# Warm-up products on TensorE, masks by tiles, and a new order between a mixed matrix and its output weights

## The diff under test

The change touches five places. TensorE gets products of `ones` and `ident` before the first scores (6), after those of step 0 (1) and after those of step 1 (8), and more products of `idle_products`, placed otherwise, beside the hidden products. VectorE builds the biases of the first tile and applies them before it builds the wide masks, and it makes later biases a step later. ScalarE takes the mix before `w_out`, converts the first part of `w_out` in two column halves, and takes the copy of `m3` over from VectorE. VectorE takes both low parts of the mix first and makes low parts of `w_out` by halves. Both engines take blocks of values ahead of parts of the weights, and split the combinations of the first half one at a time within the preparation of the first paired group.

```diff
--- before.py
+++ after.py
@@ -540,24 +540,22 @@
                 own(dve.tensor_scalar(drop0[:, :], col[:, :], ng, masked, ALU.is_ge, ALU.mult))
                 own(dve.scalar_tensor_tensor(drop0[:, :], rel0[:, :], nl, drop0[:, :], ALU.is_ge, ALU.mult))
                 own(dve.tensor_scalar(dist0[:, :], rel0[:, :], nl, None, ALU.min))
-                own(dve.tensor_scalar(drop[:, at_g], col[:, 0:GLOB], ng, masked, ALU.is_ge, ALU.mult))
-                own(dve.scalar_tensor_tensor(drop[:, :], rel[:, :], nl, drop[:, :], ALU.is_ge, ALU.mult))
-                own(dve.tensor_scalar(dist[:, :], rel[:, :], nl, None, ALU.min))
-
-                def make_bias(h):
+
+                def make_bias0(h):
 
                     slope = 2.0 ** (-8.0 * (h + 1) / HEADS)
                     dve.scalar_tensor_tensor(bias0_of(h), dist0[:, :], -slope / SCALE, drop0[:, :], ALU.mult, ALU.add)\
                         .then_inc(masks_ready, 1)
+
+                def make_bias(h):
+
+                    slope = 2.0 ** (-8.0 * (h + 1) / HEADS)
                     dve.scalar_tensor_tensor(bias_of(h), dist[:, :], -slope / SCALE, drop[:, :], ALU.mult, ALU.add)\
                         .then_inc(masks_ready, 1)
 
-                for h in range(2):
-                    make_bias(h)
-
-                def bias_scores(b, v):
+                def bias_scores(b, v, tiles=(0, 1)):
                     p, i0 = divmod(2 * v, TILES)
-                    for m in range(2):
+                    for m in tiles:
                         w = k_cols(i0 + m)[1]
                         if m == 0:
                             dve.wait_ge(scores_ready, b * STEPS + (v + 1))
@@ -662,12 +660,24 @@
                     if prev and s == MAX_STEP:
                         slot_maxima(b - 1)
 
-                for s in range(STEPS):
-
-                    dve.wait_ge(masks_ready, 2 * min(s + 2, HEADS))
+                for h in range(2):
+                    make_bias0(h)
+                dve.wait_ge(masks_ready, 2)
+                bias_scores(0, 0, (0,))
+                own(dve.tensor_scalar(drop[:, at_g], col[:, 0:GLOB], ng, masked, ALU.is_ge, ALU.mult))
+                own(dve.scalar_tensor_tensor(drop[:, :], rel[:, :], nl, drop[:, :], ALU.is_ge, ALU.mult))
+                own(dve.tensor_scalar(dist[:, :], rel[:, :], nl, None, ALU.min))
+                for h in range(2):
+                    make_bias(h)
+                dve.wait_ge(masks_ready, 4)
+                bias_scores(0, 0, (1,))
+                recips(0, 0)
+                for s in range(1, STEPS):
+                    dve.wait_ge(masks_ready, 2 * min(s + 1, HEADS))
                     step(0, s, False)
-                    if s + 2 < HEADS:
-                        make_bias(s + 2)
+                    if s + 1 < HEADS:
+                        make_bias0(s + 1)
+                        make_bias(s + 1)
                 for b in range(1, BATCH):
                     for s in range(STEPS):
                         step(b, s, True)
@@ -849,8 +859,16 @@
                 n = 2 * u + c
                 fs = slice(4 * n, 4 * n + 4)
                 dve.wait_ge(t_made, 4 * c + MADE[(2, 3)[u]])
-                dve.wait_ge(wo_hi_done, 2 * c + u + 1)
+                dve.wait_ge(wo_hi_done, 2 * c + u + 2)
                 dve.tensor_tensor(wo_lo[:, fs, :], wo_raw[:, fs, :], wo_hi[:, fs, :].bitcast(F32), ALU.subtract)\
+                    .then_inc(wo_lo_done, 1)
+
+            def wo_low_first(half):
+
+                cols = slice(half * HD, half * HD + HD)
+                dve.wait_ge(t_made, MADE[(0, 2)[half]])
+                dve.wait_ge(wo_hi_done, half + 1)
+                dve.tensor_tensor(wo_lo[:, 0:4, cols], wo_raw[:, 0:4, cols], wo_hi[:, 0:4, cols].bitcast(F32), ALU.subtract)\
                     .then_inc(wo_lo_done, 1)
 
             def t_low(c, js=range(4)):
@@ -869,10 +887,12 @@
                 dve.wait_ge(mid_act, act_at[f"mix_gh_{h}"])
                 mark(dve.tensor_tensor(mix_gl[:, h, :], bank[2 * h][:, 0:CH], mix_gh[:, h, :].bitcast(F32), ALU.subtract), f"mix_gl_{h}")
 
+            mix_low(0)
+            mix_low(1)
             combine(0, (0,))
-            mix_low(0)
+            wo_low_first(0)
             combine(0, (2,))
-            mix_low(1)
+            wo_low_first(1)
 
             def high(G, n):
                 dve.wait_ge(hi_done, G * 6 + n)
@@ -947,6 +967,8 @@
                 high(G, 1)
                 dve.tensor_tensor(a_lo[:, :, :, :], g[:, :, :, 0:P], a_hi[:, :, :, :].bitcast(F32), ALU.subtract)\
                     .then_inc(lo_done, 1)
+                if plain:
+                    t_low(0, (1,))
                 if t_lows:
                     t_low(1, (1,))
                 spent(4)
@@ -960,6 +982,8 @@
                 made(2)
                 dve.sem_inc(waits_over, 1)
                 slot_low(G, 0)
+                if plain:
+                    t_low(0, (2,))
                 if t_lows:
                     t_low(1, (2,))
                 spent(5)
@@ -973,6 +997,8 @@
                 dve.sem_inc(waits_over, 1)
                 slot_low(G, 1)
                 slot_low(G, 2)
+                if plain:
+                    t_low(0, (3,))
                 if t_lows:
                     t_low(1, (3,))
 
@@ -998,26 +1024,23 @@
                 if not last:
                     prep(G + 2, 0, (k, o, turn))
 
-            wo_low(0, 0)
+            plain_low(0, 0)
             copy_mix(1)
-            plain_low(0, 0)
             combine(0, (1,))
             plain_low_second(0, 0)
-            copy_mix(3)
             combine(0, (3,))
             wo_low(0, 1)
             plain_low(0, 1)
             plain_low_second(0, 1)
             combine(1, (0, 2))
             wo_low(1, 0)
-            combine(1, (1,))
             plain_low(1, 0)
             plain_low_second(1, 0)
-            combine(1, (3,))
+            combine(1, (1, 3))
             wo_low(1, 1)
             plain_low(1, 1)
             plain_low_second(1, 1)
-            t_low(0)
+            t_low(0, (0,))
             plain_output(0)
             prep(2, 0, plain=True)
             pair(1, 1, 0, first=True)
@@ -1149,14 +1172,22 @@
                     act.wait_ge(t_made, 4 * c + MADE[j])
                     act.activation(t_hi[j][:, fs, :], t_32[j][:, fs, :], ACT.Copy).then_inc(t_hi_done, 1)
 
-            act.wait_ge(mid_pe, pe_at["l2_1"])
-            wo_high(0)
+            def wo_high_first(half):
+                act.wait_ge(wo_in[0], 16)
+                cols = slice(half * HD, half * HD + HD)
+                act.activation(wo_hi[:, 0:4, cols], wo_raw[:, 0:4, cols], ACT.Copy).then_inc(wo_hi_done, 1)
+
+            def copy_mix(n):
+                act.wait_ge(mid_pe, pe_at[f"m{n}"])
+                act.activation(mix_blocks(n), bank[4 + n][:, :].rearrange("p (i q r) -> p i r q", i=2, r=2), ACT.Copy).then_inc(mix_act, 1)
+
             for h in range(2):
                 act.wait_ge(mid_pe, pe_at[f"mix_{h}"])
                 mark(act.activation(mix_gh[:, h, :], bank[2 * h][:, 0:CH], ACT.Copy), f"mix_gh_{h}")
-            for n in (0, 2):
-                act.wait_ge(mid_pe, pe_at[f"m{n}"])
-                act.activation(mix_blocks(n), bank[4 + n][:, :].rearrange("p (i q r) -> p i r q", i=2, r=2), ACT.Copy).then_inc(mix_act, 1)
+            wo_high_first(0)
+            copy_mix(0)
+            copy_mix(2)
+            wo_high_first(1)
 
             def relu(G, c, u, spent=None):
 
@@ -1171,8 +1202,9 @@
                 act.wait_ge(relu_done, G * 2 + (u + 1))
                 act.activation(g_s[c][:, u, :, :], g_s[c][:, u, :, :], ACT.Square).then_inc(squared, 1)
 
-            def plain_high(c, u):
-                relu(c, c, u)
+            def plain_high(c, u, rectify=True):
+                if rectify:
+                    relu(c, c, u)
                 square(c, c, u)
                 act.wait_ge(squared, c * 2 + u + 1)
                 if c == 1:
@@ -1249,28 +1281,33 @@
 
             plain_high_halves(0)
             plain_high_halves(1)
+            copy_mix(3)
             wo_high(2)
             plain_high(0, 1)
             plain_high_second(0, 1)
             wo_high(1)
             plain_high(1, 0)
             plain_high_second(1, 0)
+            relu(1, 1, 1)
             wo_high(3)
-            plain_high(1, 1)
+            plain_high(1, 1, False)
             plain_high_second(1, 1)
-            t_high(0, (0, 1, 2, 3))
+            t_high(0, (0,))
             for u in range(2):
                 relu(2, 0, u, 6)
             for u in range(2):
                 square(2, 0, u)
             blocks_high(2, 0, True)
+            t_high(0, (1,))
+            slot_high(2, 0)
+            t_high(0, (2,))
+            slot_high(2, 1)
+            t_high(0, (3,))
+            relu(3, 1, 0, 6)
             t_high(1, (0,))
-            relu(3, 1, 0, 6)
-            slot_high(2, 0)
+            slot_high(2, 2)
+            relu(3, 1, 1, 6)
             t_high(1, (1,))
```

(24 more changed lines are left out.)

## The program it belongs to

```python
# 1 windowed attention: 4 batches, 8 heads, 768 positions, head width 64
scores = scale * q @ k.T + bias            # bias: minus slope of the head times distance
scores = where(is_global | is_local, scores, -1e9)    # 8 global columns, 96 local ones
a = exp(scores - max); a = a / (sum(a) + 1e-9); attn = a @ v
x = attn.transpose(0, 2, 1, 3).reshape(3072, 512)
# 2 soft mixture: 8 experts with 4 slots each
logits = x @ phi
slot_in = softmax_over_tokens(logits).T @ x
slot_out[e] = relu(slot_in[e] @ w1[e]) @ w2[e]
y = softmax_over_slots(logits) @ slot_out
# 3 squared-relu layer
out = relu(y @ w_in) ** 2 @ w_out          # w_in 512x2048, w_out 2048x512
```

## The kernel as it stood

| | |
|---|---|
| median of three runs | 504.25 us |
| profiled execution, time | 503.34 us |
| profiled execution, span | 501.5 us |
| TensorE busy | 478.1 us (95%) |
| VectorE busy | 363.7 us (73%) |
| ScalarE busy | 345.7 us (69%) |
| GpSimd busy | 94.4 us (19%) |

### One profiled run, no edit

How to read it: one execution, slowest core, us unless ns; L and a number is a source line. 1 busy time by engine, 2 the same in 40 slices (tenths; PEclk the granted TensorE clock), 3 DMA queues, 4 the chain that set the end, 5 groups by cost and what they waited for, 6 DMA issues and landing times.

```text
span 501.5 us, 12829 instructions
## 1 busy us (share of the span) xinstructions
PE 478.1 (95%) x4594; PEld 398.8 (80%) x4594; DVE 363.7 (73%) x1026; ACT 345.7 (69%) x763; POOL 94.4 (19%) x223
## 2 busy tenths in 40 slices
PE   2999999999999998997999999999999999999996
PEld 1667776676776742336789999999999999999996
DVE  5687877786787671338998977777687776778782
ACT  2788897887888710008999887767777777777740
POOL 1545554554455404400000000000000000000000
PEclk9999999999999999998999999999999999999999
DMA  7799989885565889994000001010010101001011
GB/s 285 257 326 377 348 302 351 316 312 189 163 204 198 303 315 394 412 409 190 1 22 22 9 36 42 0 42 14 28 42 0 42 0 42 36 6 42 0 43 42
DMA packets 17979, 77.24 MB, mean 154 GB/s; under 512 B 2320, under 2 KB 2320, under 8 KB 14352
## 3 DMA queue, kind: packets, MB, share of 16 engines
q1 hardware_dynamic: 14720, 60.95, 32.9%
q10 hardware_dynamic: 3216, 15.73, 8.3%
HBM read 70.39 MB, written 6.29 MB: 153 GB/s over the span
## 4 chain that ended last, share of the span: by engine, by line
PE 76%; ACT 10%; DVE 4%; DMA 4%; issue 3%; POOL 1%; SPq 0%; DVEq 0%; ACTq 0%; POOLq 0%
PE bank L1663 15%; PE bank L1664 15%; PE bank L1665 14%; ACT probs L1044 6%; PE bank L1323 5%; PE bank L1635 4%; PE bank L1311 4%; PE bank L1338 3%; DMA wo_raw<-w_out_dram 3%; PE bank L1565 3%; PE bank L1343 2%; PE bank L1384 2%; PE bank L1306 2%; PE bank L1363 2%; ACT wo_hi L1144 1%
## 5 line engine op out<-in xcount | busy, mean ns | idle before, releaser
L1044 ACT ACTIVATE probs<-probs,nmax 128x232 f32<-128x232 f32 (+1 forms) x192 | 88.6, 462 | 31.1 <-DVE nmax L569 30.2
L479 POOL TENSOR_SCALAR probs<-probs,rden 128x232 f32<-128x232 f32 (+1 forms) x192 | 82.5, 448 | 89.0 <-DVE rden L578 89.0
L1663 PE MATMUL bank<-t_hi,s_hi 128*128 128x256 f32 x352 | 99.0, 281 | 0.0
L1664 PE MATMUL bank<-t_lo,s_hi 128*128 128x256 f32 x352 | 98.8, 281 | 0.0
L1665 PE MATMUL bank<-t_hi,s_lo 128*128 128x256 f32 x352 | 98.7, 280 | 0.0
L1167 ACT ACTIVATE g_s<-bank 128x1024 f32<-128x1024 f32 x47 | 47.9, 1022 | 29.9 <-PE bank L1635 29.9
L1215 ACT ACTIVATE s_hi<-s 128x512 fp32r<-128x512 f32 x88 | 54.8, 626 | 17.8 <-DVE s L971 13.9
L1663 PEld LDWEIGHTS bank<-t_hi,s_hi 128*128 128x128 f32 x352 | 66.6, 189 | 0.1
L1665 PEld LDWEIGHTS bank<-t_hi,s_lo 128*128 128x128 f32 x352 | 66.5, 189 | 0.0
L1664 PEld LDWEIGHTS bank<-t_lo,s_hi 128*128 128x128 f32 x352 | 66.5, 189 | 0.0
L894 DVE TENSOR_TENSOR s_lo<-s,s_hi 128x512 fp32r<-128x512 f32 x88 | 56.9, 688 | 7.0 <-DVE s L971 3.3
(11 more groups left out here) (202 smaller groups left out, 1026.8 us busy)
## 6 DMA issues: line engine op xcount, KB each, us to landing
qkv_s<-qkv_dram SPq DMA_DIRECT2D x15, 1028.0 KB, 7.5
qkv_s<-qkv_dram SPq DMA_DIRECT2D x16, 704.0 KB, 5.1
w_s<-w_dram ACTq DMA_DIRECT2D x5, 2048.0 KB, 11.3
w_s<-w_dram SPq DMA_DIRECT2D x13, 512.0 KB, 8.9
out_dram<-o_stage SPq DMA_DIRECT2D x24, 256.0 KB, 2.0
wo_raw<-w_out_dram SPq DMA_DIRECT2D x4, 1024.0 KB, 17.8
win<-w_in_dram SPq DMA_DIRECT2D x3, 1024.0 KB, 11.4
w_a<-w_dram SPq DMA_DIRECT2D x5, 512.0 KB, 6.9
```

Of the source, the lines that this page charges most:

```text
L479: last = pool.tensor_scalar(probs[:, v % 2, m, a, 0:w], probs[:, v % 2, m, a, 0:w], rden[:, v % 2, m, a:a + 1], 1.0, ALU.mult, ALU.mult)
L1044: act.activation(probs[:, v % 2, m, a, 0:w], probs[:, v % 2, m, a, 0:w], ACT.Exp, bias=nmax[:, v % 2, m, a:a + 1], scale=-1.0, accum_out=d ...
L1663: pe.matmul(OUT[n], hi, W_HI[n](at_f), start=(c == 0 and f == 0 and n in (0, 2, 4, 5)), stop=False, skip_group_check=True)
L1664: pe.matmul(OUT[n], hi, W_LO[n](at_f), start=False, stop=False, skip_group_check=True)
```

## Measured

About level: a run takes 0.25% less time than it did.

| | median, us | range | runs |
|---|---|---|---|
| before | 503.77 | 502.70 to 505.52 | 22 |
| with the change | 502.97 | 501.23 to 503.99 | 22 |

The ratio is 0.9975, 95% interval 0.9966 to 0.9984: a gain of about 1.3 us, clear of noise, where 3.4 us were forecast. The means of all runs differ by 1.24 us, the medians of the table by 0.80 us. The time lies outside the forecast range (498.8 to 502.9 us), if only just. The profiled execution with the change took 502.36 us with a span of 500.6 us, against 503.34 and 501.5 us before; TensorE is busy for 484.0 us (97%), of which the new products are a part.

A forecast was written before the change was run, and what follows sets the result against it. TensorE was taken to bound almost the whole span: 504.25 - 1.2 (start) - 2.5 (middle) + 0.3 (ScalarE or VectorE falling behind) = 500.85 us. Predicted 500.8 us, 8 times in 10 between 498.8 and 502.9 us.

The forecast's parts named there:

- the start: First 20 us: faster transposes and scores, earlier first denominators; 1.7 us at best, 1.2 us counted as arriving.
- the middle: Mixed hidden matrix to first output products: mix taken before w_out, rectified blocks about 2.1 us earlier; 2.5 us counted.
- The lead that the change builds: TensorE's gain by the beginning of the paired groups: 1.2 us from the first 20 us, 2.5 us from the output passage.
- the stall of 1.14 us: TensorE's wait before the paired groups, to be removed by taking the last block's rectifier ahead of its weight part.
- The step that failed: From the paired groups on TensorE is full, so its lead stays, less 0.3 us if ScalarE or VectorE falls behind.
- Masks by tiles: At the start, biasing tile 0 before the wide masks: first denominators only about 0.3 us earlier.
- the lead of the attention: Gain from the first 20 us: of 1.7 us, 1.2 arrive, part being absorbed by idle time and weight transfers.

The follow-up runs named there:

- the two repairs: The kernel with the change, with relu(3,1,0) moved ahead and the start's unused products split around a wait for the third exponential: 501.06 us, ratio 0.9950.

## Review

### Why the prediction was wrong

**The main cause.** With the change TensorE is ahead, and ScalarE and VectorE are not ahead enough to keep it fed. Between the landing of `w_out` (about 225 us) and 277 us these two split `w_out` and its combinations beside the blocks of values, and TensorE meets the end of that queue. The row has the busy time of PE, PEld, DVE, ACT and POOL in that stretch with the change:

```profile
225.20:277.00 51.80, 48.97 (x298) 43.71 (x297) 47.57 (x52) 49.84 (x61) 0.00 (x0) 0.97 0.13 51
```

One hidden product that TensorE starts near the end of that queue, the same in every kernel, serves as a mark. What the start gained or lost in a profile shifts it, so it is counted here from ScalarE's first conversion of `w_out`:

| kernel | first conversion, us | hidden product, us | between, us |
|---|---|---|---|
| before | 225.57 | 277.40 | 51.8 |
| the change | 225.14 | 276.63 | 51.5 |
| its edits of the middle alone | 225.77 | 276.83 | 51.1 |
| the clock held up by unused products | 225.25 | 276.42 | 51.2 |
| one rectifier moved ahead | 225.80 | 276.48 | 50.7 |
| that, and the start's products in two parts | 223.92 | 274.79 | 50.9 |
| besides, only the order of ScalarE's and VectorE's work changed | 224.18 | 273.04 | 48.9 |
| in place of the order, most squares of two groups left out | 223.99 | 273.27 | 49.3 |

Taking away the stall or the slow clock took 0.3 to 0.8 us off it. A new order of the same operations took 2.0 us more, and less work on ScalarE 1.6 us: the kernel took 498.93 and 499.35 us, against 501.06 us with the two repairs alone. So the middle, for which the prediction had 2.2 us left at the end, gave 0.8 us when its edits ran alone (502.93 us); the start, for which it had 1.2 us, gave 0.8 us alone (503.00 us). The middle fell short by 1.4 us through the queue: in the profile of its edits alone the clock never fell, and yet a lead of 3.47 us at 256 us was one of 0.57 us at the mark. The start fell short by 0.4 us; its profile has the fall of the clock that is told below.

**The lead that the change builds: right in its sum, by luck in its parts.** The prediction had TensorE 3.7 us ahead when the paired groups begin: 1.2 us from the start, 2.5 us from the middle. The profile has 4.09 us at 255.47 us. But `w_out` landed only 0.43 us earlier, and the middle's edits alone, with the attention no more than 0.05 us ahead, gave 3.47 us: the start's part was too large and the middle's too small by about as much. The first output product started 2.98 us earlier, and the stall of 1.14 us at 247.5 us went, as said. The kernel before also lost time to its clock there, which the prediction did not count: behind a stall of 3.43 us that ended at 228.42 us, its granted clock was 0.50 from 230 to 232 us, and it is 1.00 with the change.

**The step that failed.** Once the paired groups begin, said the prediction, TensorE "is full, so the lead stays", less 0.3 us for ScalarE or VectorE falling behind. In the profile 3.5 us were given back within 10 us: 1.9 us in a stall of TensorE, which waited at 259.3 us for a rectifier that ScalarE ran at 258.2 us though its input was there at 252.9 us, and 1.6 us because the granted clock then fell to its lower level from 260.2 to 263.7 us. That TensorE was busy in all of the 20 us behind 260 us in the kernel before was taken to mean that it alone set the pace. The same windows of before show ScalarE at 10.00 of 10 us from 260 to 270 us and VectorE at 8.72 (PE, PEld, DVE, ACT, POOL):

```profile
260.00:270.00 10.00, 10.00 (x86) 10.00 (x85) 8.72 (x13) 10.00 (x14) 0.00 (x0) 1.00 0.15 56
```

TensorE was full because the other two were just ahead of it. With the rectifier moved ahead stalls came at 268.9 and 274.9 us, with the clock held up at 274.9 us: the amount and order of the work on ScalarE and VectorE, and not either symptom, is the cause.

**The start: mis-sized, and not there each time.** The prediction put 1.7 us at best and 1.2 us arriving. The profiled execution had 1.35 us at the end of the attention. But five kernels were profiled with the products as in the change, and in four of them (with one rectifier moved, with the clock of the middle held, with the start alone, and with GpSimd converting) TensorE ran the last 16 instructions of them in 2.05 us and not in 2.90, was done at 10.2 to 10.4 us, stood for 2.2 to 2.4 us, and was granted the lower clock from about 13 to about 17 us, under the transposes and scores that were to gain; those had a lead of 0.04 to 0.41 us. Among the 22 timed runs of the change, the four in which the granted clock is 1.000 over the whole span took 501.23 to 501.58 us, the six at 0.989 or less 503.37 to 503.99 us, and the median is 502.97 us. So about 1.5 us of the time comes and goes with the clock, in the start and the middle together; the rest of the miss is there at full clock too. With the products in two parts and a wait for an exponential between them no profile had the fall, and the median was 501.82 us against 502.97 us. The Trainium skill (TensorE: Matmul & The Clock Gate, Part 1) says that the point at which the clock rises varies between runs of one kernel; these traces of five kernels with the same TensorE program up to there agree: read from the spacing of the products, full rate begins between 6 and 7.5 us in four and at about 11 us in the fifth.

**Masks by tiles.** The prediction had the first denominators 0.3 us earlier; they came 0.13 us earlier. Alone the masks gave 1.0005 of the time before. Beside the products they add 0.4 us of lead: 1.35 us with both, 0.95 us with the products alone, from one profile each.

**Do transfers swallow the lead of the attention?** The prediction took 0.5 us off for that and for idle time. With the products in two parts and nothing else, `w_out` landed 1.1 us earlier with a lead of 0.95 us, and the span ended 1.0 us earlier. Nothing is swallowed there. With the whole change the lead was 1.35 us and `w_out` landed 0.43 us earlier; with the products in two parts besides, the lead was the same and it landed at least 1.57 us earlier. The difference lies ahead of its transfer: to issue the two last parts of `w_in` the queue took 1.95 us in the first, 0.80 us in the second and 1.02 us before, and the issue of `w_out` began at 209.68, 208.53 and 210.09 us. Why the queue was slower in one profile was not tried.

**What stays open.** How much of the 1.6 us of slow clock is worth anything by itself: holding the clock up gave no gain that can be measured (502.46 us against 502.97 us). In the profiles it is 0.3 to 0.6 us: from the first conversion of `w_out` to the hidden product of the table it is 51.1 and 51.2 us in the two where the clock stayed up (the edits of the middle alone, and unused products in the stall), and 51.5 and 51.7 us in the two where it fell (the change, and the change with the start's products in two parts). It did not fall in each execution either; with the edits of the middle alone the same stall of 1.75 us was followed by full clock.

### What to carry to other kernels

An engine at 100% in a window is the limit only if those that feed it have slack in that window; before a lead is carried to the end of a kernel, lay the feeders' queues beside it and count what they have left, since removing one stall shows the next. Where the feeders are full, look for their pauses and fill these: an order of the same operations was worth 2.1 us here, more than the whole change. Unused products meant to keep TensorE's clock up took 2.05 us in one execution and 2.90 us in another here, and where they ended early the clock fell under the real work; so tie a part of them to an event near that work and do not count on their number.

### What was not expected of the hardware

VectorE's subtractions with an fp32r result slowed down while GpSimd converted f32 to fp32r: from 2.29 to 3.01 us for 128x2048, from 0.68 to 1.52 us for 128x512, in each case 0.7 to 0.85 us more. Two operations with f32 results took 1.22 us as ever; they began 0.15 and 0.03 us before a conversion of GpSimd, the slowed ones while conversions were under way. The Trainium skill (GPSIMD Engine Reference, 1. Specifications) says that GpSimd's way to SBUF is shared with VectorE and contended by VectorE instructions with two SBUF inputs, which these are; the trace agrees, but for the two spared ones, which have two SBUF inputs as well; whether it is the order of starting or the type of the result that spared them, no run here shows. GpSimd took 6.59 us for three conversions of 128x1024 and 1.97 us for one, ScalarE about 1 us for each.

The same 16 instructions of unused products took 2.05 us in one execution and 2.90 us in another, at the same place of the same program. The granted clock reads 1.00 in the windows of both, as it does in the kernel before from 13 to 15 us, where four transposes took 1.12 us and not 0.66; so in the first microseconds of these profiles the slower rate shows only in the spacing of the products.
